# First layers of two MLPs as 2x2 block products with seven multiplications, with split weights kept in DRAM

## The chip, the core and the metric

The kernel runs on one core of one Trainium2 chip. The metric is the device time of one execution in microseconds (us). Three runs of the kernel before took 1066.23, 1067.85 and 1067.91 us: median 1067.85.

## What is computed

Linear attention over 4 batches x 8 heads x 576 tokens with head size 64, then two MLPs over all 2304 tokens with 512 features, all in float32:

```python
proj = x @ w_phi; proj = proj - max(abs(proj)); phi(x) = [exp(proj), exp(-proj)]
attn = phi(q) @ (phi(k).T @ v) / (phi(q) @ sum(phi(k)) + 1e-6)      # per head
x = attn as 2304 x 512
x = relu(x @ w_in)**2 @ w_out                                       # 512 -> 2048 -> 512
out = (sigmoid(x @ w_gate) * (x @ w_val)) @ w_out2                  # 512 -> 1536 -> 512
```

## The kernel before

Five engines run one instruction stream each, and every dependence is a semaphore wait written by hand (`wait_ge`, `then_inc`); each engine works through its own stream strictly in order. TensorE (PE) multiplies, ScalarE (ACT) and VectorE (DVE) work on the results, GpSimd (POOL) helps, SyncE (SP) issues all DMAs.

**Split operands.** A float32 operand is held as two float32r parts: the top part is a cast by ACT, and the rest (operand minus top) is a subtraction. A product is the sum of three matmuls, `TERMS = ((0, 0), (0, 1), (1, 0))` (L349): top x top, top x rest, rest x top. Each operand of every MLP matmul is split this way: x by ACT (L615) and DVE (L833), weights by ACT (L621, L625, L702) and POOL (L181, L186, L243), hidden values by ACT (L636, L725) and DVE (L839, L870).

**Attention.** 8 units (half a batch each). PE projects, transposes and weighs; DVE shifts by the row maximum, and takes reciprocals of the denominators (`invert`, L797, three per group of heads); ACT takes exponentials and copies numerators (`copy_num`, L556); POOL splits q and k and divides (`divide`, L192), which writes x. The last unit has its own call on each engine (PE L448, ACT L670, DVE L831), and into it the first preparations for the MLP are placed.

**First MLP.** Six blocks of 384 tokens, 16 chunks of 128 hidden values each. Per chunk PE does `up` (L454: 4 parts of the 512 features x 3 terms = 12 matmuls of 384 columns) and, two chunks later, `down1` (L465: 12 matmuls). y_ps collects all 16 chunks of a block in four PSUM banks, and ACT copies it to x at the block's end. ACT takes relu, DVE squares. The split weights of all 16 chunks stay in SBUF (w1, w2); they are loaded and split chunk by chunk during the first block.

**Second MLP.** Six blocks of 384 tokens, 12 chunks: `up` for gate (12 matmuls), `up` for val (12), `down2` (L487: 9 matmuls of 512 columns) into three banks. Its weights (w3) overlay those of the first MLP, so their loading and splitting starts when the first MLP has used its own: POOL L243 to L249, SP L322 to L337.

The order around the change is thus set by the engines' hand-written queues alone: what stands in front of an instruction in its engine's stream is waited for, whether it is needed or not.

Of the kernel before, what the change touches and what calls it, by code (L numbers as in the profile page):

```python
# [5 lines left out]
ALU = mybir.AluOpType  # L6
# [7 lines left out]
P = 128  # L14
# [3 lines left out]
def linear_attention_then_two_mlps(nc, q_t, k_t, v_n, w_phi, w_in, w_out, w_gate, w_val, w_out2, out):  # L18
# [4 lines left out]

    UNITS, _, ROWS = q_t.shape
# [5 lines left out]
    DM = w_out.shape[2]  # L30
    KC = DM // P
    C1 = w_in.shape[0]
    C2 = w_gate.shape[0]
    BLK = 384
    BLOCKS = TOKENS // BLK
    PIECE = 192
    PPB = SEQ // PIECE
    SUBS = BLK // P
# [6 lines left out]
    assert 2 * D == P and DF == P and TILES == 9 and KC == 4 and BLK == 2 * PIECE and DM == 512  # L45

    with ExitStack() as ctx:
        def sem(name):
            return ctx.enter_context(nc.semaphore(name))

        x = ctx.enter_context(nc.sbuf_tensor("x", [P, TOKENS // PIECE, KC, PIECE], F32))
        x_batch = x[:].rearrange("p (b r) k s -> p b r k s", r=PPB)
        x_block = x[:].rearrange("p (t r) k s -> p t r k s", r=2)
        out_rows = x[:].rearrange("p (t r) k s -> p t (r k s)", r=2).rearrange("p t (s n) -> p t s n", s=SUBS)

        x_split = ctx.enter_context(nc.sbuf_tensor("x_split", [P, 2, KC, 2, PIECE], F32R))  # L60

        stage = ctx.enter_context(nc.sbuf_tensor("stage", [P, 3, 512], F32))


        with ExitStack() as sub:
# [6 lines left out]


            k_in = sb("k_in", [P, 2, ROWS])
            q_in = sb("q_in", [P, 2, ROWS])
            k_split = sb("k_split", [P, 2, ROWS], F32R)
            q_split = sb("q_split", [P, 2, ROWS], F32R)

            k_feat = sb("k_feat", [P, 2, TILES, 2, 2, DF])


# [3 lines left out]

            kv = sb("kv", [P, 2, 2, 2, 2, 3 * D])

# [7 lines left out]
            q_feat = sb("q_feat", [P, 2, 2, ROWS])  # L95


# [6 lines left out]
        with ExitStack() as sub:  # L104
            w1 = sub.enter_context(nc.sbuf_tensor("w1", [P, C1, 2, KC * P], F32R))
            w2 = sub.enter_context(nc.sbuf_tensor("w2", [P, C1, 2, DM], F32R))
            relu = sub.enter_context(nc.sbuf_tensor("relu", [P, 2, BLK], F32))
            sq = sub.enter_context(nc.sbuf_tensor("sq", [P, 2, BLK], F32))
            sq_split = sub.enter_context(nc.sbuf_tensor("sq_split", [P, 2, 2, BLK], F32R))

            sub.enter_context(nc.sbuf_tensor("gap", [P, 2048], F32))
            stage_b = sub.enter_context(nc.sbuf_tensor("stage_b", [P, 512], F32))
            h_ps = sub.enter_context(nc.psum_tensor("h_ps", [P, 2, 512], F32))
            y_ps = sub.enter_context(nc.psum_tensor("y_ps", [P, KC, 512], F32))

        w3_stage = [stage, out_rows[:, 0]]
        w3 = ctx.enter_context(nc.sbuf_tensor("w3", [P, C2, 3, 2, 512], F32R))  # L120
        gated = ctx.enter_context(nc.sbuf_tensor("gated", [P, 2, BLK], F32))
        gated_split = ctx.enter_context(nc.sbuf_tensor("gated_split", [P, 2, 2, BLK], F32R))

        gate_ps = ctx.enter_context(nc.psum_tensor("gate_ps", [P, 2, 512], F32))
        out_ps = ctx.enter_context(nc.psum_tensor("out_ps", [P, KC, 512], F32))
        val_ps = ctx.enter_context(nc.psum_tensor("val_ps", [P, 2, 512], F32))


# [12 lines left out]
        x_hi, x_lo = sem("x_hi"), sem("x_lo")  # L141
        w1_landed = [sem(f"w1_landed{i}") for i in range(2)]
        w2_landed = [sem(f"w2_landed{i}") for i in range(2)]
        w3_landed = [[sem(f"w3_landed{i}_{s}") for s in range(2)] for i in range(3)]
# [28 lines left out]
        def _(pool):  # L173
# [7 lines left out]
            def w1_rest(c, s):  # L181
                pool.wait_ge(w1_hi, c + 1)
                nc.gpsimd.tensor_tensor(w1[:, c, 1, :], stage[:, s, :], w1[:, c, 0, :].bitcast(F32),
                                        ALU.subtract).then_inc(w1_lo, 1)
# [740 lines left out]
```

## Time and profile before

| what | value |
|---|---|
| runs, median of 3 | 1067.85 us (1066.23 to 1067.91) |
| profiled execution, first to last instruction (span) | 1067.0 us |
| median of the runs minus that span | 0.85 us |
| instructions | 16929 |
| attention (to the first MLP matmul) | 0 to 209.4 us |
| first MLP | 209.4 to about 609 us |
| second MLP | about 609 to 1064 us |
| DMA moved | 37.06 MB, mean 35 GB/s |

The profile lists one execution. Busy time is the time in which an engine works on instructions; a matmul's weight load (PEld) overlaps the matmul before it. L numbers are lines of the kernel before. A wait is put down to the instruction that ended it. Clock 1.00 is TensorE's full granted clock, 2.4 GHz; its other level is 1.2 GHz.

### The profile page before, as it was taken

What the parts mean: (1) busy time and instruction counts of PE and PEld (TensorE: products, weight loads), DVE (VectorE), ACT (ScalarE), POOL (GpSimd) and SP (SyncE); (2) the same over time, 40 slices, a digit from 0 to 9 for tenths busy, and PEclk for the clock granted to TensorE, in tenths of its full rate; (3) what the DMA queues carried; (4) which work ended last, traced back from release to release, by engine and by line L of the source; (5) the groups of instructions that cost most, each with busy time, mean ns of one, the idle gap of its engine ahead of it and who ended that gap; (6) DMA issues with size and microseconds to landing.
All of it is one profiled execution on the core that took longest, in us unless ns stands there. A gap on an engine that the chain in (4) does not pass through costs nothing.

```text
span 1067.0 us, 16929 instructions
## 1 busy us (share of the span) xinstructions
PE 1053.3 (99%) x6216; PEld 1021.1 (96%) x6216; DVE 383.0 (36%) x599; ACT 400.3 (38%) x833; POOL 163.7 (15%) x144
## 2 busy tenths in 40 slices
PE   6999999999999999999999999999999999999998
PEld 6999999999999999999999989999999999999997
DVE  5688788852323323233232321221211211212111
ACT  4777777754323223232242344311211211212211
POOL 4333333386000000000000165300000000000000
PEclk8999999999999999999999999999999999999999
DMA  6222220143000000000000054100000000000000
GB/s 180 68 67 77 77 79 29 30 139 109 30 0 0 0 0 0 0 0 0 0 0 0 18 169 130 40 0 0 29 0 0 29 0 0 29 0 0 30 0 29
DMA packets 34613, 37.06 MB, mean 35 GB/s; under 512 B 21152, under 2 KB 21664, under 8 KB 34592
## 3 DMA queue, kind: packets, MB, share of 16 engines
q1 hardware_dynamic: 34592, 36.78, 11.5%
q8 instruction: 13, 0.21, 0.1%
q14 instruction: 8, 0.07, 0.0%
HBM read 32.05 MB, written 4.72 MB: 34 GB/s over the span
## 4 chain that ended last, share of the span: by engine, by line
PE 97%; DMA 1%; DVE 1%; ACT 0%; SPq 0%; issue 0%; POOL 0%; DVEq 0%; POOLq 0%; ACTq 0%
PE h_ps L459 19%; PE y_ps L470 18%; PE gate_ps L459 14%; PE out_ps L497 14%; PE val_ps L459 14%; PE kv_ps L377 6%; PE num_ps L406 6%; PE proj_ps L363 5%; PE q_tr_ps L388 2%; DMA q_in<-q_t 1%; DVE x_split L836 0%; DMA x<-w_gate 0%; SPq L268 0%; DVE k_shift L792 0%; ACT q_split L531 0%
## 5 line engine op out<-in xcount | busy, mean ns | idle before, releaser
L459 PE MATMUL h_ps<-x_split,w 128*128 128x384 f32 x1152 | 213.6, 334 | 0.0
L470 PE MATMUL y_ps<-sq_split,w 128*128 128x384 f32 x1152 | 213.2, 334 | 0.0
L459 PEld LDWEIGHTS h_ps<-x_split,w 128*128 128x128 f32 x1152 | 200.8, 188 | 0.4 <-issue 0.4
L470 PEld LDWEIGHTS y_ps<-sq_split,w 128*128 128x128 f32 x1152 | 200.9, 188 | 0.0
L459 PE MATMUL gate_ps<-x_split,w 128*128 128x384 f32 x864 | 164.1, 338 | 2.0 <-POOL w L248 2.0
L459 PE MATMUL val_ps<-x_split,w 128*128 128x384 f32 x864 | 162.0, 335 | 0.0
L459 PEld LDWEIGHTS gate_ps<-x_split,w 128*128 128x128 f32 x864 | 153.9, 189 | 7.6 <-POOL w L248 2.3
L497 PE MATMUL out_ps<-w,gated_split 128*128 128x512 f32 x648 | 159.1, 392 | 0.0
L459 PEld LDWEIGHTS val_ps<-x_split,w 128*128 128x128 f32 x864 | 151.6, 189 | 0.0
L497 PEld LDWEIGHTS out_ps<-w,gated_split 128*128 128x128 f32 x648 | 120.7, 188 | 22.5
L729 ACT CAST gated_split<-gated 128x384 fp32r<-128x384 f32 x72 | 37.0, 514 | 236.9 <-PE out_ps L497 211.9
L873 DVE TENSOR_TENSOR gated<-val_ps,gated 128x384 f32<-128x384 f32 x72 | 40.2, 558 | 231.4 <-PE val_ps L459 227.6
L841 DVE TENSOR_TENSOR sq<-relu 128x384 f32<-128x384 f32 x96 | 56.8, 592 | 141.4 <-ACT relu L633 141.4
L843 DVE TENSOR_TENSOR sq_split<-sq,sq_split 128x384 fp32r<-128x384 f32 x96 | 55.9, 582 | 128.2 <-ACT sq_split L641 128.2
L641 ACT CAST sq_split<-sq 128x384 fp32r<-128x384 f32 x96 | 49.3, 514 | 131.9 <-PE y_ps L470 118.8
L633 ACT ACTIVATE relu<-h_ps 128x384 f32<-128x384 f32 x96 | 47.3, 493 | 129.4 <-PE h_ps L459 128.8
L875 DVE TENSOR_TENSOR gated_split<-gated,gated_split 128x384 fp32r<-128x384 f32 x72 | 41.2, 572 | 127.5 <-ACT gated_split L729 127.5
L248 POOL TENSOR_TENSOR w<-stage,w 128x512 f32 x18 | 23.4, 1310 | 349.6 <-ACT w L704 349.6
L722 ACT ACTIVATE gated<-gate_ps 128x384 f32<-128x384 f32 x72 | 35.5, 493 | 98.9 <-PE gate_ps L459 98.9
L377 PE MATMUL kv_ps<-v_one,k_feat 128*128 128x130 f32 x576 | 70.9, 278 | 0.0
L406 PE MATMUL num_ps<-q_feat,kv 128*128 128x192 f32 x384 | 68.2, 327 | 0.3
L377 PEld LDWEIGHTS kv_ps<-v_one,k_feat 128*128 128x128 f32 x576 | 68.3, 194 | 0.0
(51 smaller groups left out, 815.8 us busy)
## 6 DMA issues: line engine op xcount, KB each, us to landing
q_in<-q_t SPq DMA_DIRECT2D x8, 576.0 KB, 3.8
out<-x SPq DMA_DIRECT2D x18, 256.0 KB, 2.1
v_one<-v_n SPq DMA_DIRECT2D x32, 128.0 KB, 2.4
stage<-w_in SPq DMA_DIRECT2D x16, 256.0 KB, 2.6
k_in<-k_t SPq DMA_DIRECT2D x7, 576.0 KB, 3.7
stage<-w_out SPq DMA_DIRECT2D x14, 256.0 KB, 2.5
stage_b<-w_out SPq DMA_DIRECT2D x8, 256.0 KB, 2.7
stage<-w_gate SPq DMA_DIRECT2D x6, 256.0 KB, 2.8
```

The source lines that it names most:

```text
L363: mm = nc.tensor.matmul(proj_ps[:, slot, 2 * (t % 2):2 * (t % 2) + 2, :], src[:, a, t * P:(t + 1) * P], w_diag_split[:, b, :], start=n == ...
L377: mm = nc.tensor.matmul(kv_ps[:, sign, 0:2 * D + 2], k_feat[:, s, t, g, sign], v_one[:, s, g, t], start=t == 0, stop=t == TILES - 1)
L406: mm = nc.tensor.matmul(num_ps[:, h % 2, r, 0:PIECE], stationary[:, sign, :], q_feat[:, g, sign, at:at + PIECE], start=sign == 0, stop=sig ...
L459: mm = nc.tensor.matmul(acc, wt, x_split[:, b, k], start=k == 0 and n == 0, stop=k == KC - 1 and n == 2)
L470: mm = nc.tensor.matmul(y_ps[:, d, 0:BLK], w2[:, c, a, d * P:(d + 1) * P], sq_split[:, c % 2, b, :], start=c == 0 and n == 0, stop=c == C1 ...
L497: mm = nc.tensor.matmul(out_ps[:, s, :], gated_split[:, c % 2, a, s * P:(s + 1) * P], w3[:, c, 2, b, :], start=c == 0 and n == 0, stop=c = ...
L633: nc.scalar.activation(relu[:, s], h_ps[:, s, 0:BLK], ACT.Relu).then_inc(relu_done, 1)
L641: nc.scalar.copy(sq_split[:, s, 0, :], sq[:, s]).then_inc(sq_hi, 1)
L841: nc.vector.tensor_tensor(sq[:, s], relu[:, s], relu[:, s], ALU.mult).then_inc(sq_done, 1)
L843: nc.vector.tensor_tensor(sq_split[:, s, 1, :], sq[:, s], sq_split[:, s, 0, :].bitcast(F32), ALU.subtract).then_inc(sq_lo, 1)
L873: nc.vector.tensor_tensor(gated[:, s], val_ps[:, s, 0:BLK], gated[:, s], ALU.mult).then_inc(gated_done, 1)
L875: nc.vector.tensor_tensor(gated_split[:, s, 1, :], gated[:, s], gated_split[:, s, 0, :].bitcast(F32), ALU.subtract).then_inc(gated_lo, 1)
```

## The change

**Block products.** Blocks have 768 tokens (3 per MLP). In a first layer the 512 features, the 768 tokens and a pair of chunks (256 hidden values) are halved each, and the 2x2 by 2x2 product of blocks is formed with seven products instead of eight. Each product is 2 parts of the features x 3 terms = 6 matmuls of 384 columns; a pair (`unit`) is 42. The seven left operands are three blocks of the weights and four sums or differences of blocks (s_raw, by POOL); the seven right operands are three blocks of x and four differences (x_diff, by DVE), of which two share a buffer at a time. The results land in PSUM banks A, B and D. ACT copies product 1 out of bank A (`copy_s1`) before product 4 accumulates there, and DVE forms the four output tiles with five additions (`combine`). The first MLP has 24 units; the second has 36 (gate and val alternate).

**Second layers.** The output of a second layer is no longer collected in PSUM over a block: each pair's result goes through one of two y_ps banks and DVE adds it to x (`sum_up`), 8 results of 6 matmuls a pair in the first MLP, 6 in the second.

**Weights.** The split weights are not kept in SBUF. In an MLP's first block they are prepared (POOL sums and subtracts, ACT casts), used, and stored to DRAM (`keep_up`, `keep_dn`); in the other two blocks they are read from there, three buffers for units (1.84 MB each), two for second layers (1.05 MB). a_raw has two buffers, s_raw and d_raw have one.

**Splitting x.** x_ops holds the seven split right operands once. At a block's end ACT writes the tops as the last unit's products finish, POOL the rests (`x_rest`). For the very first block DVE takes the rests (`x0_rest`), within the last attention unit. relu and square are ACT's, and MLP loops are written out instead of looped.

The diff, cut to its core:

```diff
-    BLK = 384
+    TB = 768
+    HALF = TB // 2
+        x_diff = ctx.enter_context(nc.sbuf_tensor("x_diff", [P, 2, 2, HALF], F32))
+        x_ops = ctx.enter_context(nc.sbuf_tensor("x_ops", [P, OPS, 2, 2, HALF], F32R))
+        def steps():
+            for blk in range(2 * NB):
...
+                for p in range(n):
+                    for u in units_of(q0 + p):
+                        yield "up", u, q0 + p
+                    if p >= 1:
+                        yield "down", q0 + p - 1, q0 + p - 1
+                yield "down", q0 + n - 1, q0 + n - 1
...
         @block.gpsimd
+            def block_sums(n):
...
+                nc.gpsimd.tensor_tensor(s_raw[:, 0, :], a21, a22, ALU.add).then_inc(s_set, 1)
+                nc.gpsimd.tensor_tensor(s_raw[:, 2, :], a11, a21, ALU.subtract).then_inc(s_set, 1)
...
+                nc.gpsimd.tensor_tensor(s_raw[:, 1, :], s_raw[:, 0, :], a11, ALU.subtract).then_inc(s_set, 1)
...
+                nc.gpsimd.tensor_tensor(s_raw[:, 3, :], a12, s_raw[:, 1, :], ALU.subtract).then_inc(s_set, 1)
+            def blocks_rest(u):
...
+                nc.gpsimd.tensor_tensor(up_w[u % 3][:, 1, 0:3, :], a_raw[:, n % 2, 0:3, :], ...
+            def sums_rest(u):
...
+                nc.gpsimd.tensor_tensor(up_w[u % 3][:, 1, 3:7, :], s_raw[:], ...
             for g in range(2):
                 divide(UNITS - 2, g, BATCHES - 1, 0)
+            blocks_rest(0)
+            pool.wait_ge(kv_done, 2 * UNITS)
+            block_sums(0)
+            sums_rest(0)
+            dn_rest(0)
             divide(UNITS - 1, 0, BATCHES - 1, 1)
+            block_sums(1)
+            blocks_rest(1)
+            sums_rest(1)
             divide(UNITS - 1, 1, BATCHES - 1, 1)
+            block_sums(2)
+            blocks_rest(2)
+            sums_rest(2)
+            dn_rest(1)
+            for kind, n, q in steps():
...
+                if kind == "up":
+                    if n == last_unit(blk) and blk + 1 < 2 * NB:
+                        for i in range(OPS):
+                            x_rest(blk + 1, i)
+                    if n + 3 < US and prepared_up(n + 3) is not None:
+                        block_sums(prepared_up(n + 3))
+                        blocks_rest(n + 3)
+                        sums_rest(n + 3)
+                elif n + 2 < QS and prepared_dn(n + 2) is not None:
+                    dn_rest(n + 2)
         @block.sync
+                        keep_up(n + 3)
+                        if prepared_up(n + 3) + 2 < PREP_UP:
+                            load_blocks(prepared_up(n + 3) + 2)
...
+                            keep_dn(n + 2)
+                            if prepared_dn(n + 2) + 1 < PREP_DN:
+                                load_rows(prepared_dn(n + 2) + 1)
         @block.tensor
+            PRODUCTS = ((0, bank_a), (4, bank_b), (3, bank_d), (1, bank_a), (5, bank_b), (6, bank_d), (2, bank_b))
+            def up(u, q):
...
+                    if i == 3:
+                        pe.wait_ge(s1_copied, u + 1)
+                    if i >= 4:
+                        pe.wait_ge(sum_set, 5 * u + i - 3)
+                    for k in range(2):
+                        for m, (wp, xp) in enumerate(TERMS):
+                            mm = nc.tensor.matmul(bank[u % 2], up_w[u % 3][:, wp, a, k * P:(k + 1) * P],
+                                                  x_ops[:, i, xp, k, :], ...
+            def down(q):
...
+                for n in range(YN if q < Q2 else ON):
+                    o = y_before(q) + n
+                    if o >= 2:
+                        pe.wait_ge(y_summed, o - 1)
...
         @block.scalar
+            def prepare_after(kind, n):
+                if kind == "up" and n + 3 < US and prepared_up(n + 3) is not None:
+                    blocks_top(n + 3)
+                    sums_top(n + 3)
+                if kind == "down" and n + 2 < QS and prepared_dn(n + 2) is not None:
+                    dn_top(n + 2)
...
+            unit(UNITS - 1, 1, lambda h: copy_num(UNITS - 2, h), prepare_ops, prepare_x)
             copy_num(UNITS - 1, 1)
+            act.wait_ge(kv_done, 2 * UNITS)
+            sums_top(0)
+            x_top(0, 4)
+            dn_top(0)
             copy_num(UNITS - 1, 2)
+            x_top(0, 5)
+            x_top(0, 6)
             copy_num(UNITS - 1, 3)
+            blocks_top(1)
+            sums_top(1)
+            copy_s1(0)
+            for kind, n, q in steps():
...
+                if kind == "up" and n == 0:
+                    relu_first(0)
+                    square(0, 0)
+                    g_top(0, 0)
+                    blocks_top(2)
+                    sums_top(2)
+                    dn_top(1)
+                elif kind == "up" and q < Q2:
+                    copy_s1(n)
...
+                    relu_first(n)
+                    square(n, 0)
+                    g_top(q, 0)
+                    if ends:
+                        x_top(blk + 1, 0)
+                        x_top(blk + 1, 1)
...
+                        sigmoid_first(n)
+                        sigmoid_rest(n)
...
+                    prepare_after(kind, n)
         @block.vector
+            unit(UNITS - 1, lambda g, r: invert(UNITS - 2, g, r), prepare_ops)
+            x0_rest(3)
+            differ(0, 2)
             for r in range(PPB):
                 invert(UNITS - 1, 0, r)
+            x0_rest(4)
+            x0_rest(5)
+            differ(0, 3)
+            x0_rest(6)
...
+                    if n == 0:
+                        for r in range(PPB):
+                            invert(UNITS - 1, 1, r)
...
+                    for i in range(results):
+                        if late and p >= 0 and i == results // 2:
+                            g_rest(q + 1, 0)
+                        if late and i == results - 2:
+                            g_rest(q + 1, 1)
+                        sum_up(q, i)
+                    if blk + 1 < 2 * NB and p == pairs - 3:
+                        differ(blk + 1, 0)
+                        differ(blk + 1, 1)
+                    if blk + 1 < 2 * NB and p == pairs - 2:
+                        differ(blk + 1, 2)
+                        differ(blk + 1, 3)
```

In the last unit of attention, `prepare_ops` gives ACT x_top(0) to x_top(3) behind the q_exp of that unit, and DVE differ(0, 0), differ(0, 1) and x0_rest(0) to x0_rest(2), the latter three between the second and the third reciprocal of `invert(UNITS - 2, 1, ...)`.

## Rows read from the trace of the kernel before

**Rows 1.** The page, part 1: busy time of each engine.
```profile
PE 1053.3 (99%) x6216; PEld 1021.1 (96%) x6216; DVE 383.0 (36%) x599; ACT 400.3 (38%) x833; POOL 163.7 (15%) x144
```

**Rows 2.** Windows: stretch, length, each engine's busy us, clock, DMA share, GB/s.
```profile
210.00:230.00 20.00, 19.95 (x116) 19.64 (x115) 15.96 (x15) 11.53 (x23) 17.97 (x13) 1.00 0.42 128
230.00:276.00 46.00, 46.00 (x267) 46.00 (x266) 13.73 (x26) 22.46 (x45) 24.49 (x19) 1.00 0.38 111
276.00:409.00 133.00, 133.00 (x769) 133.00 (x768) 39.60 (x72) 39.18 (x81) 0.00 (x0) 1.00 0.00 0
...
616.00:640.00 24.00, 24.00 (x122) 22.91 (x121) 5.18 (x8) 9.63 (x19) 16.31 (x13) 0.93 0.50 157
```

**Rows 3.** The chain that ended last, in order of time: start, us, what.
```profile
276.59 6.24 PE h_ps L459 x36
...
682.26 6.16 PE out_ps L497 x27
688.42 2.10 PE gate_ps L459 x12
...
763.49 2.10 PE gate_ps L459 x12
```

**Rows 4.** Timeline where the MLPs meet: start, us, instruction, what it waited for.
```profile
606.75 3.98 DVE L836 TENSOR_TENSOR x_split<-x,x_split 128x384 fp32r<-128x384 f32 x4 [0.38 <-ACT x_split L619]
...
609.23 2.35 PE L459 MATMUL gate_ps<-x_split,w 128*128 128x384 f32 x12
...
610.79 0.47 PEld L459 LDWEIGHTS gate_ps<-x_split,w 128*128 128x128 f32 x3 [0.15 <-DVE x_split L836]
```

**Rows 5.** Groups by line and shape: count, busy us, mean ns, idle before.
```profile
L641 ACT CAST sq_split<-sq 128x384 fp32r<-128x384 f32 x96 | 49.3, 514 | 131.9 <-PE y_ps L470 118.8 <-DVE sq L841 13.1
...
L873 DVE TENSOR_TENSOR gated<-val_ps,gated 128x384 f32<-128x384 f32 x72 | 40.2, 558 | 231.4 <-PE val_ps L459 227.6 <-ACT gated L722 3.8
...
L203 POOL TENSOR_TENSOR k_split<-k_in,k_split 128x384 fp32r<-128x384 f32 x24 | 24.0, 1002 | 18.0 <-ACT k_split L531 18.0
...
L248 POOL TENSOR_TENSOR w<-stage,w 128x512 f32 x18 | 23.4, 1310 | 349.6 <-ACT w L704 349.6
...
L792 DVE TENSOR_TENSOR k_shift<-proj_ps,row_max 128x512 f32<-128x512 f32 x32 | 22.1, 692 | 4.4 <-ACT k_feat L539 1.3
...
L195 POOL TENSOR_TENSOR x<-num,den 128x576 f32 x12 | 16.9, 1412 | 56.1 <-DVE den L799 56.1
...
L704 ACT CAST w<-stage 128x512 f32 x12 | 7.4, 615 | 0.0
```

**Rows 6.** Timeline of a second MLP's chunk, gate to val.
```profile
1055.18 2.09 PEld L459 LDWEIGHTS val_ps<-x_split,w 128*128 128x128 f32 x12
1055.35 2.24 PE L459 MATMUL val_ps<-x_split,w 128*128 128x384 f32 x12
1055.63 0.49 ACT L722 ACTIVATE gated<-gate_ps 128x384 f32<-128x384 f32 x1 [1.67 <-PE gate_ps L459]
```

**Rows 7.** DVE's groups in 200:230, POOL at work beside them.
```profile
L843 DVE TENSOR_TENSOR sq_split<-sq,sq_split 128x384 fp32r<-128x384 f32 x5 | 5.1, 1016 | 2.9 <-ACT sq_split L641 2.9
```

**Rows 8.** DVE's groups in 230:276.
```profile
L843 DVE TENSOR_TENSOR sq_split<-sq,sq_split 128x384 fp32r<-128x384 f32 x11 | 6.1, 559 | 17.0 <-ACT sq_split L641 17.0
```

**Rows 9.** Timeline of the last attention unit and the first MLP's start.
```profile
198.40 3.78 DVE L799 RECIPROCAL den<-den 128x192 f32<-128x192 f32 x3 [3.11 <-ACT den L561]
199.05 0.87 ACT L550 ACTIVATE q_feat<-q_tr_ps 128x384 f32<-128x384 f32 x2
...
200.65 0.90 ACT L550 ACTIVATE q_feat<-q_tr_ps 128x384 f32<-128x384 f32 x2
...
202.25 1.59 POOL L195 TENSOR_TENSOR x<-num,den 128x576 f32<-128x576 f32 x1 [8.07 <-DVE den L799]
...
209.42 6.86 PE L459 MATMUL h_ps<-x_split,w 128*128 128x384 f32 x36
```

**Rows 10.** DMA issues: count, KB each, median us to landing.
```profile
stage<-w_in SPq DMA_DIRECT2D x16, 256.0 KB, 2.6
```

More of the change, by code:

```diff
@@ new lines, in dn_stores, with dn_loads, home_up, home_dn @@
+        def dn_stores(q):
+            return sum(prepared_dn(n) is not None for n in range(q % 2, q + 1, 2))
+        def dn_loads(q):
+            return sum(prepared_dn(n) is None for n in range(q % 2, q + 1, 2))
+        def home_up(u):
+            return u % PAIRS[0] if u < U2 else U2 + (u - U2) % (2 * PAIRS[1])
+        def home_dn(q):
+            return q % PAIRS[0] if q < Q2 else Q2 + (q - Q2) % PAIRS[1]
+        def y_before(q):
+            return YN * q if q <= Q2 else YN * Q2 + ON * (q - Q2)
@@ L519, in _ @@
+            for kind, n, q in steps():
+                if kind == "up":
+                    up(n, q)
+                else:
+                    down(n)
         @block.scalar
@@ new lines, in sums_top, with dn_top @@
+            def sums_top(u):
+                n = prepared_up(u)
+                act.wait_ge(s_set, 4 * n + 4)
+                nc.scalar.copy(up_w[u % 3][:, 0, 3:7, :], s_raw[:]).then_inc(up_hi, 1)
+            def dn_top(q):
+                n = prepared_dn(q)
+                act.wait_ge(d_landed, 16 * (n + 1))
+                if q >= 2:
+                    act.wait_ge(y_done, y_before(q - 1))
+                    if prepared_dn(q - 2) is not None:
+                        act.wait_ge(dn_stored[q % 2], 16 * dn_stores(q - 2))
+                nc.scalar.copy(dn_w[:, q % 2, 0], d_raw[:]).then_inc(dn_hi, 1)
@@ L765, in _, with hid_free @@
[L765 to L774 removed]
+            def hid_free(u):
+                v = u - 4
+                if v < 0:
+                    return
+                if v >= U2 and (v - U2) % 2 == 0:
+                    act.wait_ge(gated_set, 2 * ((v - U2) // 2) + 2)
+                else:
+                    act.wait_ge(g_lo, 2 * (v if v < U2 else Q2 + (v - U2) // 2) + 2)
@@ new lines, in _ @@
+            for kind, n, q in steps():
+                blk, p, pairs = block_of(q)
+                if kind == "up" and q < Q2:
+                    combine(n, 0)
+                    combine(n, 1)
+                    if p == 1:
+                        g_rest(q - 1, 0)
+                    combine(n, 2)
+                    combine(n, 3)
+                    if p == 1:
+                        g_rest(q - 1, 1)
+                    combine(n, 4)
+                    if n == 0:
+                        for r in range(PPB):
+                            invert(UNITS - 1, 1, r)
+                elif kind == "up":
+                    gates = (n - U2) % 2 == 0
+                    combine(n, 0)
+                    combine(n, 1)
+                    if p == 1 and gates:
+                        g_rest(q - 1, 0)
+                    combine(n, 2)
+                    if not gates:
+                        gate_first(n)
+                    combine(n, 3)
+                    if p == 1 and gates:
+                        g_rest(q - 1, 1)
+                    combine(n, 4)
+                    if not gates:
+                        gate(n, 0)
+                        gate(n, 1)
+                else:
+                    late = p + 1 < pairs
+                    results = YN if q < Q2 else ON
+                    for i in range(results):
[10 more added lines that the diff above has]
+                        differ(blk + 1, 3)
```

750 lines of the change are left out of this document (399 added, 351 removed).

## Prediction

> **What bounds the kernel now.** The page first: TensorE is busy for 99% of the span, DVE, ACT and POOL for 36, 38 and 15% [rows 1]. The windows then say that this is a steady bound and no average over stages: in 230:276 and 276:409 PE is busy for 46.00 of 46.00 and 133.00 of 133.00 us, and the POOL work and 111 GB/s of DMA beside it in the first of these slow nothing [rows 2]. The chain of waits gives the unit prices: 36 matmuls of 384 columns take 6.24 us, 0.1733 each; 27 of 512 take 6.16, 0.228 each [rows 3]. Two losses are to be seen. The second block of the second MLP starts at 688.42 and the third at 763.49, 75.07 us later [rows 3], but the first starts at 609.23 [rows 4] and so takes 79.2: 4.1 us go where the MLPs meet. The clock fell there as well: 0.93 of full over the 24 us of 616:640 [rows 2], which is 3.4 us at the lower level of 1.2 GHz and costs 1.7. So only TensorE's work counts today, and the question is what the change uncovers.
>
> **What it removes.** A pair of chunks over 768 tokens takes 48 matmuls of 384 columns in a first layer and will take 42. With 24 + 36 units that is 60 x 6 = 360 fewer, x 0.1733 = 62.4 us [rows 3]. The second layers keep their 1152 and 648. The first weights of the second MLP are prepared during the first MLP, so the 4.1 us go too; what is late there next is priced below. 1067.0 - 62.4 - 4.1 = 1000.5 us is the span if all the rest is covered.
>
> **Prices of the new instructions.** POOL takes 1002, 1310 and 1412 ns for 384, 512 and 576 columns [rows 5], about 2.2 ns a column; estimates from that are 0.72 us for 256, 1.86 for 768 and 2.42 for 1024. So one unit's weights cost POOL 2.9 (block_sums, four of 256), 1.86 (blocks_rest) and 2.42 (sums_rest), and a pair's second-layer weights 2.42 (dn_rest). ACT takes 514 ns for 384 and 615 for 512 [rows 5]: 0.82 for 768, 1.02 for 1024. DVE takes 558 for 384 with a PSUM input and 692 for 512 [rows 5]: 0.96 for 768. A consumer starts 0.28 us after PE's last issue of a group (1055.35 to 1055.63) [rows 6]. PE's weight load follows DVE's end by 0.06 (606.75 + 3.98, 610.79) [rows 4], and a matmul its weight load by 0.17 (1055.18, 1055.35) [rows 6].
>
> **POOL in DVE's way.** DVE's subtraction with both inputs in SBUF has a mean of 1016 ns in 200:230, where POOL works nearly without a break [rows 7], and 559 in 230:276 [rows 8]; its product with an input in PSUM has 558 over the whole run [rows 5]. I take it that one waits for the other's whole instruction, so a g_rest behind a 768-column x_rest waits up to 1.86. The Trainium skill has the same rule (SBUF — State Buffer, section "Who interferes with whom": a DVE instruction with two SBUF inputs and a GpSimd instruction that reads SBUF exclude each other, while one with a single SBUF input is free). Were the two merely sharing, at a factor of 1016/559, the held places below would cost 0.5 us less each.
>
> **Start, +36.5 us (33 to 40).** The weights of units 0 to 3 go through POOL's one queue while PE has nothing else to do. (1) divide of unit 6: DVE's third reciprocal now stands behind x0_rest(2), which needs ACT's x_top(2). ACT from 199.05: 1.60 to the next q_exp (200.65), then x_top 0.82, q_exp 0.90, x_top 0.82, q_exp 0.87, x_top 0.82, so 204.9; then 0.96, a reciprocal 1.3 (three took 3.78 from 198.40) and the divide 1.5 (1.59 from 202.25) [rows 9]: 208.7 instead of 203.8. (2) From there in queue order to copy_s1(0): blocks_rest 1.86, block_sums 2.9, sums_top 1.02, sums_rest 2.42, dn_rest 2.42, divide 1.5, block_sums(1) 2.9, sums_top(1) 1.02, the copy 0.5 = 16.5, so 225.2. PE begins the MLP at 209.4 [rows 9] and needs that copy for its fourth product, at 212.5: 12.7 us. Six DVE subtractions of 0.96 come between POOL's instructions and add 0 to 5.8; I take 3. (3) After unit 0: last combine 0.84, three reciprocals 3.9, divide 1.5, block_sums(2) 2.9, blocks_rest 1.86, sums_rest 2.42, dn_rest(1) 2.42, block_sums(3) 2.9, sums_top(3) 1.02, copy_s1(1) 0.5 = 20.3, for ACT's queue has sums_top(3) ahead of copy_s1(1), and behind that copy stand DVE's combines and PE's fourth product. PE wants it 3.1 us after unit 0: 17.4 with the restart. (4) Two cold returns of 1.7 [rows 2]: 3.4.
>
> **Second layers of the first MLP, +16.0 (0 to 16).** y_ps has two banks; a result is 6 x 0.1733 = 1.04 us of PE, and DVE adds it in 0.56, with two g_rest of 0.96 on the way. The fourth sum ends 4.16 + 0.28 + 0.56 = 5.0 after the layer's start, g_rest 5.96, the fifth sum 6.55; PE goes on at 6.8, where it wanted 6.24: 0.6 in 14 layers, 8.4. In four layers of the first block POOL has begun blocks_rest at 4.4 (behind ACT's relu, squares and tops) and g_rest ends at 7.3: 1.9 each, 7.6. Nothing of it is left if the engines fall apart in time as in [rows 8], hence the end at 0.
>
> **Ends of blocks, +7.6 (3 to 8) in the first MLP and +8.8 (3 to 9) in the second.** x_ops is single, so in the last two second layers POOL runs seven x_rest of 1.86 and DVE two g_rest and two differ between them. From the last unit's end: x_rest(1) runs from 3.8 to 5.7, g_rest ends 6.7, PE's seventh result starts at 7.5, not 6.24; the second g_rest waits for x_rest(2) and ends 9.5, the last layer starts at 10.35, not 8.3; differ(2) waits for x_rest(3), differ(3) ends 13.4, and the layer ends at 20.4, not 16.6: 3.8, at two ends. The same steps in the second MLP (8.2 us a layer): 4.4, at two ends.
>
> **Between the MLPs, +15.8 (10 to 25).** The same 3.8; then copy_s1(24) stands in ACT's queue behind dn_top(25). The seventh x_rest ends 19.0 after unit 23; then block_sums(26) 2.9, blocks_rest, sums_rest and dn_rest(24) 6.7, SP's store and the load into the single d_raw 3.0 (a 256 KB load takes 2.6 [rows 10]), dn_top 1.02 and the copy 0.5: 33.1. PE wants it at 20.4 + 3.1 = 23.5: 10.3 with the restart, and 1.7 cold. If the load queues behind two kept blocks (2.9 MB at 111/0.38 = 292 GB/s [rows 2]), 10 more: the upper end.
>
> **First block of the second MLP, +11.9 (6 to 12).** After a gate unit ACT does sigmoid_rest (to 1.7), blocks_top 0.82, sums_top 1.02, the copy 0.5: 4.05, where PE wants it at 3.1; with the restart 1.2, five times, and 1.7 once. Three second layers meet POOL, 1.4 each. **Its other second layers, +7 (0 to 7):** the gate product ends 2.4 after the val unit, the first sum is 0.6 late: 0.7 x 10.
>
> Beside this, ACT's squares and sigmoids and the reads of kept weights (4.7 MB in 22.8 us, 207 GB/s, against 292) are covered by PE; without that cover they are the second rival. The tail is as before.
>
> 1000.5 + 36.5 + 16.0 + 16.4 + 15.8 + 11.9 + 7 = 1104.1. The median of the runs lies 0.85 above the profiled span: **1105**.
>
> **Rivals.** *Preparation stays covered (faster).* Place: POOL's chain ahead of copy_s1 of units 0, 1 and 24. If POOL's new widths cost about 1.04 ns a column, as DVE's do, the chains shrink by 14 us at the start and 9 between the MLPs, and holds and block ends by some 27: 1055. It decides from about that price on, near half of the rows'. For it: no 256- or 1024-column instruction is in the trace. Against: the three widths that are lie on one line [rows 5]. *Kept weights come late (far slower).* At 150 GB/s a pair's 4.7 MB take 31.5 us against some 25: 6.5 x 12 = 78, 1183. Against: 292 GB/s at full share [rows 2]. *No lock.* Start -3, first MLP -5, ends -12, second MLP -3, hand-over half hidden -8: 1074. *Not what it says.* If a matmul took 1/7 longer in the new order, 62.4 us more: 1167. Nothing in [rows 2] moves that rate.
>
> **Numbers.** My sum 0.61 (own range 1080 to 1122), no lock 0.13, covered 0.18, late weights or no saving 0.08. A measurement here tells 0.2% (2.1 us) from no change, as the runs lie within 0.16%. Faster 0.19 (covered and a little of no lock), same 0.03, slower 0.78. The range 1050 to 1124 takes in my sum, no lock and covered, and leaves the late weights out.
>
> **What would show it.** Right: some 360 matmuls fewer at 0.173 us; PE's longest waits on ACT's copy of the first product, of 12 to 16, 17 and 10 us, with a lower clock behind each; POOL's 1024 columns near 2.4 us; g_rest well over 0.96 in the first blocks; short waits of PE on DVE's sums in every pair. Wrong: a PE that never waits on ACT in its first 60 us of the MLPs, waits on DMA in the later blocks, or another matmul price.

## The result and the profile after

The kernel after takes **1094.61 us** (median of 4 runs, 1094.08 to 1095.6) against 1067.88 before (4 runs, 1066.23 to 1068.65): ratio **1.0258**, 95% interval 1.0241 to 1.0274. It is slower by 26.7 us, although it does 360 matmuls less. The profiled execution has a span of 1092.9.

The page of the kernel after, part 1, answers to [rows 1]:

```profile
PE 1009.9 (92%) x5856; PEld 961.0 (88%) x5856; DVE 678.7 (62%) x984; ACT 446.1 (41%) x752; POOL 330.6 (30%) x245
```

TensorE has 6216 - 5856 = 360 matmuls less and is busy 43.4 us less (the lower clock of some stretches is in that), but its share fell from 99 to 92%. DVE went from 383 to 679 us, POOL from 164 to 331. What TensorE waits for tells where the span went (waits of PE in the kernel after: line, releaser, us in total, times, longest):

```profile
PE ab_ps L609 <- ACT hid L815: 23.6, 3, 15.7
PE a_ps L609 <- ACT hid L815: 18.5, 6, 16.2
PE y_ps L630 <- DVE x L1052: 11.8, 14, 1.6
...
PE y_ps L634 <- DVE x L1052: 5.2, 8, 0.9
PE ab_ps L609 <- POOL up_w L309: 4.2, 1, 4.2
```

L815 is `copy_s1`. Three of the waits for it, two at the start and one where the MLPs meet, are 6.87 + 16.18 + 15.72 = 38.8 of the 63.3 us in these rows. The others are many short waits on DVE's sums, and one on POOL. There is no wait of PE on a DMA. PE's timeline shows the three, and the one on POOL, with the matmuls behind each; the first row is the first matmul of the MLPs:

```profile
211.30 1.35 PE L609 MATMUL ab_ps<-x_ops,up_w 128*128 128x384 f32 x6
...
216.89 2.29 PE L609 MATMUL ab_ps<-x_ops,up_w 128*128 128x384 f32 x6 [4.24 <-POOL up_w L309]
...
227.97 4.18 PE L609 MATMUL ab_ps<-x_ops,up_w 128*128 128x384 f32 x12 [6.87 <-ACT hid L815]
...
253.88 2.29 PE L609 MATMUL a_ps<-x_ops,up_w 128*128 128x384 f32 x6 [16.18 <-ACT hid L815]
...
261.57 6.51 PE L630 MATMUL y_ps<-g_split,dn_w 128*128 128x384 f32 x36 [0.43 <-issue]
...
643.04 2.24 PE L609 MATMUL ab_ps<-x_ops,up_w 128*128 128x384 f32 x12
645.12 1.21 PE L609 MATMUL d_ps<-x_ops,up_w 128*128 128x384 f32 x6
662.05 4.18 PE L609 MATMUL ab_ps<-x_ops,up_w 128*128 128x384 f32 x12 [15.72 <-ACT hid L815]
```

Beside the wait, each stop costs again: 12 matmuls that take 2.24 us otherwise take 4.18 behind it. The windows of the kernel after (columns as in [rows 2]) say why, and that in the MLPs it happens in the two stretches that hold these stops:

```profile
209.00:262.00 53.00, 24.88 (x99) 23.49 (x100) 23.99 (x22) 22.00 (x31) 40.73 (x32) 0.68 0.59 224
262.00:623.90 361.90, 349.29 (x1980) 342.00 (x1980) 221.39 (x339) 149.21 (x207) 86.72 (x52) 1.00 0.53 193
623.90:668.20 44.30, 26.93 (x139) 25.70 (x139) 16.56 (x25) 15.03 (x20) 28.53 (x19) 0.81 0.36 133
668.20:1090.00 421.80, 410.47 (x2120) 374.47 (x2118) 255.37 (x382) 106.25 (x159) 102.47 (x68) 1.00 0.57 208
```

The granted clock is 0.68 and 0.81 there, a mixture of the two levels (1.2 and 2.4 GHz), and 1.00 in the rest of the MLPs. What held the third copy is in ACT's timeline between the MLPs:

```profile
645.60 1.04 ACT L761 CAST dn_w<-d_raw 128x1024 fp32r<-128x1024 f32 x1
660.48 1.04 ACT L761 CAST dn_w<-d_raw 128x1024 fp32r<-128x1024 f32 x1 [13.84 <-DMA d_raw<-w_out]
661.43 0.47 ACT L815 COPY hid<-ab_ps 128x384 f32<-128x384 f32 x1
```

The copy that TensorE wanted at 646.3 (its last issue before the stop, 645.12 + 1.21) stands behind `dn_top(25)`, whose rows TensorE needs only at 718.68, 72 us later, and that waits for a load of 512 KB.

### The profile page after: what moved, and what is told of

It is laid out like the page before. It is cut to its first block, busy times and chain, and to the rows that moved or that the text cites. A ratio compares the mean times of both kernels' runs of the same rounds, so it can differ in the third digit from the quotient of the medians.

```text
span 1092.9 us, 15661 instructions
## 1 busy us (share of the span) xinstructions
PE 1009.9 (92%) x5856; PEld 961.0 (88%) x5856; DVE 678.7 (62%) x984; ACT 446.1 (41%) x752; POOL 330.6 (30%) x245
## 3 DMA queue, kind: packets, MB, share of 16 engines
HBM read 134.81 MB, written 56.10 MB: 175 GB/s over the span
## 4 chain that ended last, share of the span: by engine, by line
PE 81%; issue 6%; DVE 5%; POOL 4%; ACT 2%; DMA 1%; SPq 0%; DVEq 0%; ACTq 0%; POOLq 0%
PE y_ps L630 15%; PE bd_ps L609 13%; PE ab_ps L609 13%; PE y_ps L634 12%; PE kv_ps L502 6%; PE a_ps L609 6%; PE d_ps L609 5%; PE num_ps L531 5%; PE proj_ps L488 4%; DVE x L1052 1%; DVE g_split L1035 1%; PE q_tr_ps L513 1%; DVE x_diff L990 1%; DMA d_raw<-w_out 1%; POOL up_w L309 1%
## 5 line engine op out<-in xcount | busy, mean ns | idle before, releaser
L630 PE MATMUL y_ps<-g_split,dn_w 128*128 128x384 f32 x1152 | 209.8, 337 | 13.8 <-DVE x L1052 11.8
L630 PEld LDWEIGHTS y_ps<-g_split,dn_w 128*128 128x128 f32 x1152 | 199.0, 188 | 22.0 <-DVE x L1052 16.8
L609 PE MATMUL ab_ps<-x_ops,up_w 128*128 128x384 f32 x900 | 176.6, 342 | 29.7 <-ACT hid L815 23.6
L1052 DVE TENSOR_TENSOR x<-y_ps,x 128x384 f32<-128x384 f32 (+1 forms) x258 | 152.8, 600 | 77.6 <-PE y_ps L630 50.5
L609 PEld LDWEIGHTS ab_ps<-x_ops,up_w 128*128 128x128 f32 x900 | 161.6, 192 | 32.9 <-issue 23.4
L609 PE MATMUL bd_ps<-x_ops,up_w 128*128 128x384 f32 x900 | 167.7, 337 | 0.9 <-DVE hid L1030 0.9
L634 PE MATMUL y_ps<-dn_w,g_split 128*128 128x512 f32 x648 | 155.3, 395 | 5.8 <-DVE x L1052 5.2
L609 PEld LDWEIGHTS bd_ps<-x_ops,up_w 128*128 128x128 f32 x900 | 158.9, 190 | 1.2 <-DVE hid L1030 1.2
L634 PEld LDWEIGHTS y_ps<-dn_w,g_split 128*128 128x128 f32 x648 | 119.5, 188 | 37.7 <-DVE x L1052 9.3
L1035 DVE TENSOR_TENSOR g_split<-hid,g_split 128x768 fp32r<-128x768 f32 x84 | 113.8, 1354 | 0.0
```

Of the source, the lines that this page charges most:

```text
L609: mm = nc.tensor.matmul(bank[u % 2], up_w[u % 3][:, wp, a, k * P:(k + 1) * P], x_ops[:, i, xp, k, :], start=i < 3 and k == 0 and m == 0, s ...
L630: mm = nc.tensor.matmul(y_ps[:, o % 2, 0:HALF], dn_w[:, q % 2, wp, c, n % KC * P:(n % KC + 1) * P], g, start=c == 0 and m == 0, stop=c == ...
L634: mm = nc.tensor.matmul(y_ps[:, o % 2, :], g, dn_w[:, q % 2, gp, c, :], start=c == 0 and m == 0, stop=c == 1 and m == 2)
L1035: nc.vector.tensor_tensor(g_split[:, q % 2, 1, 2 * j:2 * j + 2, :], hid[:, u % 4, 2 * j:2 * j + 2, :], g_split[:, q % 2, 0, 2 * j:2 * j + ...
L1052: nc.vector.tensor_tensor(to, of, to, ALU.add).then_inc(y_summed, 1)
```

## Experiments

A ratio is always to the kernel before, measured beside the version in question; it took 1067.5 to 1067.8 us there.

**The copies first.** ACT's `copy_s1(0)` goes ahead of `blocks_top(1)` and `sums_top(1)`; the preparation due after units 0 to 2 is issued after the next unit; `dn_top(25)` and `dn_rest(25)` go behind the sums of unit 27.

```diff
+            copy_s1(0)
             blocks_top(1)
             sums_top(1)
-            copy_s1(0)
...
                     g_top(0, 0)
-                    blocks_top(2)
-                    sums_top(2)
-                    dn_top(1)
...
+                if kind == "up":
+                    if n == 1:
+                        blocks_top(2)
+                        sums_top(2)
+                        dn_top(1)
+                    for step in late:
+                        prepare_after(*step)
+                    late = []
+                if n < 3:
+                    late.append((kind, n))
```

> Theory (the two long stops of TensorE are made by the order of ScalarE's queue: the copy of the first product stands behind roundings that wait for GpSimd and for a load, which TensorE doesn't need yet): the stops of 6.9 and 16.2 us at the start and of 15.7 us between the MLPs shrink to 1 or 2 us each, the first second layer starts at about 243 instead of 261.6, the first unit of the second MLP takes about 10 us instead of 25.2, and the time falls by 28 to 36 us, to 1059 to 1067. Rival (GpSimd has too little time for the preparation, whatever the order): the copies come early, but TensorE then waits for the sums of blocks themselves in the next units, with up_w from GpSimd named as what ended the wait, and the time stays above 1080.

Measured: 1079.66 us, ratio to before 1.011 (1.0085 to 1.0135). The three stops went: the first second layer starts at 238.85, and unit 24 takes 8.4 us (635.93 to 644.29). But only 15 of the 28 to 36 us were gained. PE's timeline shows new stops, two units and four units on, and in the second MLP:

```profile
255.27 4.21 PE L611 MATMUL ab_ps<-x_ops,up_w 128*128 128x384 f32 x12 [3.69 <-ACT hid L817]
...
296.23 4.21 PE L611 MATMUL ab_ps<-x_ops,up_w 128*128 128x384 f32 x12 [3.66 <-ACT hid L817]
...
662.58 4.21 PE L611 MATMUL ab_ps<-x_ops,up_w 128*128 128x384 f32 x12 [6.61 <-ACT hid L817]
```

So the time came out next to the rival's "above 1080" (the runs go from 1076.55 to 1080.79), and the waits where the theory has them: on ACT's copy, none of them on `up_w` from POOL beyond the 4.3 us at the start. ACT's timeline of this kernel has the cause of the first:

```profile
253.79 1.04 ACT L754 CAST up_w<-s_raw 128x1024 fp32r<-128x1024 f32 x1 [8.35 <-POOL s_raw L298]
254.74 0.47 ACT L817 COPY hid<-ab_ps 128x384 f32<-128x384 f32 x1
```

Again a copy stands behind a `sums_top` that waits for POOL. Moving three places was not enough; the rule had to be "no rounding that waits for POOL between a unit's start and its copy".

**The same rule everywhere.** ACT issues `blocks_top(n + 3)` at a unit's end and `sums_top` only behind the next unit's copy; POOL and SP follow in the same order, POOL's `blocks_rest(0)` goes ahead of its divisions, `dn_rest(0)` behind `sums_rest(1)`, `x_top(0, 6)` behind `sums_top(1)`, and SP loads rows ahead of the store of the last ones.

```diff
                 elif kind == "up" and q < Q2:
                     copy_s1(n)
+                    after_copy(n)
...
-                    prepare_after(kind, n)
+                at_end(kind, n)
...
+            def after_copy(n):
+                if 2 <= n <= 6:
+                    sums_top(n + 1)
+                if 5 <= n <= 7:
+                    dn_top(n)
+                if n >= PAIRS[0] and n + 2 < US and prepared_up(n + 2) is not None:
+                    sums_top(n + 2)
+                if n == U2 + 1:
+                    dn_top(Q2 + 1)
...
```

> Every rounding of sums, which waits for GpSimd, is issued by ScalarE only behind the next copy of a first product; GpSimd and the queue of transfers follow in the same order, GpSimd's first low part goes ahead of its divisions, and the rows for the second layer are loaded ahead of the store of the last ones. Theory (the first rearrangement only moved the stops, to the third, fifth and twenty-seventh unit, where a copy again stood behind such a rounding; each stop of 3.7 us there cost some 3 more at the lower clock): no stop of over 2.5 us behind ScalarE is left after the start, the first second layer begins at 234 to 238, and the time is 1045 to 1055, below the kernel before. Rival (GpSimd's throughput is the limit): TensorE then waits for up_w from GpSimd, and the time stays at 1070 or more.

Measured: **1058.27** us, 0.9918 (0.9902 to 0.9935): 0.8% below the kernel before, 36.3 us below the kernel after. The rival is out: PE's wait on `up_w` is 2.5 us in all. After the start, one stop of PE behind ACT is over 2.5 us (3.88) where none was expected, and the start keeps one of 6.87 behind DVE. The first second layer started at 241.62, not at 234 to 238, and the time is 3 us above its range:

```profile
226.83 2.26 PE L626 MATMUL ab_ps<-x_ops,up_w 128*128 128x384 f32 x6 [6.87 <-DVE hid L1070]
...
654.80 1.47 PE L626 MATMUL a_ps<-x_ops,up_w 128*128 128x384 f32 x6 [3.88 <-ACT hid L830]
...
223.18 3.04 DVE L1036 TENSOR_TENSOR x_ops<-x_diff,x_ops 128x768 fp32r<-128x768 f32 x1 [3.92 <-ACT x_ops L791]
...
652.81 0.84 ACT L869 ACTIVATE hid<-hid 128x768 f32<-128x768 f32 x1 [2.84 <-DVE hid L1070]
654.28 0.47 ACT L830 COPY hid<-a_ps 128x384 f32<-128x384 f32 x1
```

The first is queue order on another engine: DVE makes `x0_rest(6)` ahead of `combine(0, 0)`, and that rest (the row at 223.18) waits 3.92 us for a cast, `x_top(0, 6)`, that this very edit had put behind `sums_top(1)`. The second is queue order on ACT: the copy stands behind a sigmoid, which waits 2.84 us for DVE.

**Two more.** Both stops of the last version are taken on, in that version: `x_top(0, 6)` goes back ahead of `sums_top(1)`, the first two combines go ahead of `x0_rest(6)`, and the sigmoid goes behind the next unit's copy.

```diff
             copy_s1(0)
             blocks_top(1)
+            x_top(0, 6)
             sums_top(1)
-            x_top(0, 6)
...
             x0_rest(5)
+            combine(0, 0)
+            combine(0, 1)
             differ(0, 3)
             x0_rest(6)
...
                     copy_s1(n)
+                    if (n - U2) % 2 == 0 and p == 1:
+                        g_top(q - 1, 1)
                     after_copy(n)
```

> The two stops that the last order left (6.9 us at the start, where VectorE makes a low part before it takes up the first product; 3.9 us in the first block of the second MLP, where a copy stands behind a sigmoid that waits for VectorE) are taken away by moving VectorE's first two additions ahead of that low part, and ScalarE's second rounding of the gated values ahead of the rounding of sums. Theory (stops are queue order): both fall below 2 us, the granted clock comes back earlier there, and the time falls by 6 to 12 us, to 1046 to 1053. Rival (something else is late at the same moment, so that another wait takes their place): 1056 or more.

Measured: **1049.17** us, 0.9838 (0.9819 to 0.9856), the fastest version, 45.4 us below the kernel after with the same arithmetic. Both stops are gone, PE waits for ACT's copies 0.2 us in all, and the mean granted clock is 0.995, as before the change (0.975 after it). PE's longer waits in the MLPs are these:

```profile
PE y_ps L647 <- DVE x L1095: 14.2, 14, 2.8
PE y_ps L651 <- DVE x L1095: 5.5, 8, 1.0
...
PE y_ps L651 <- DVE x L1092: 2.9, 1, 2.9
PE ab_ps L626 <- POOL up_w L309: 2.5, 1, 2.5
```

All but the last are waits for DVE's sums and copies out of PSUM, the second part of the loss.

**POOL's preparation on one column**, in the kernel after. All four parts are cut so: `block_sums`, `blocks_rest`, `sums_rest` and `dn_rest`; the cut below shows one. So it leaves out not only the low parts of the later weights but most of their sums of blocks as well.

```diff
+                c = slice(0, 256 if n < 3 else 1)
-                nc.gpsimd.tensor_tensor(up_w[u % 3][:, 1, 3:7, :], s_raw[:],
+                nc.gpsimd.tensor_tensor(up_w[u % 3][:, 1, 3:7, c], s_raw[:, :, c],
...
```

> From the fourth first-layer unit and the third second-layer pair on, GpSimd's preparation instructions work on one column instead of 256 (the low parts of those weights are then not computed, so later units multiply by old low parts; counts of instructions, waits and transfers stay). Theory (the second layers beside the preparation are slow because GpSimd holds VectorE back): the four of the first MLP with 0.9 to 1.6 us more and the two at its end with 1.6 and 1.8 fall to 0.2 to 0.4, the first block of the second MLP loses most of its 11 us, the stop between the MLPs 5 to 8 us because its chain is shorter, and the start 2 us; the time falls by 20 to 28 us, to 1067 to 1075. Rival (those second layers are slow by the form of the sums, 384 tokens for 512): they stay at 9.9 us, only the chains shorten, and the time stays at 1082 to 1086.

Measured: 1074.41 us, 1.0068 (1.0049 to 1.0087), 20.2 less. In the kernel after, one second layer beside the preparation looks like this, DVE's timeline first, then POOL's and PE's:

```profile
296.51 0.56 DVE L1052 TENSOR_TENSOR x<-y_ps,x 128x384 f32<-128x384 f32 x1 [0.48 <-PE y_ps L630]
...
299.63 0.56 DVE L1052 TENSOR_TENSOR x<-y_ps,x 128x384 f32<-128x384 f32 x1 [0.48 <-PE y_ps L630]
300.10 2.34 DVE L1035 TENSOR_TENSOR g_split<-hid,g_split 128x768 fp32r<-128x768 f32 x1
302.37 1.01 DVE L1052 TENSOR_TENSOR x<-y_ps,x 128x384 f32<-128x384 f32 x2
303.30 2.20 DVE L1035 TENSOR_TENSOR g_split<-hid,g_split 128x768 fp32r<-128x768 f32 x1
...
299.78 1.84 POOL L303 TENSOR_TENSOR up_w<-a_raw,up_w 128x768 fp32r<-128x768 f32 x1 [5.14 <-ACT up_w L747]
301.58 3.10 POOL L309 TENSOR_TENSOR up_w<-s_raw,up_w 128x1024 fp32r<-128x1024 f32 x1
...
295.27 6.41 PE L630 MATMUL y_ps<-g_split,dn_w 128*128 128x384 f32 x36
302.96 2.35 PE L630 MATMUL y_ps<-g_split,dn_w 128*128 128x384 f32 x12 [1.29 <-DVE x L1052]
```

and with POOL's work on one column, DVE's timeline of the same layer:

```profile
296.28 0.56 DVE L1057 TENSOR_TENSOR x<-y_ps,x 128x384 f32<-128x384 f32 x1 [0.48 <-PE y_ps L635]
296.75 0.95 DVE L1040 TENSOR_TENSOR g_split<-hid,g_split 128x768 fp32r<-128x768 f32 x1
297.62 0.55 DVE L1057 TENSOR_TENSOR x<-y_ps,x 128x384 f32<-128x384 f32 x1
...
298.84 0.95 DVE L1040 TENSOR_TENSOR g_split<-hid,g_split 128x768 fp32r<-128x768 f32 x1
```

`g_rest` takes 0.95 instead of 2.34 and 2.20, the sums behind it come in time, and PE's 1.29 us wait there is gone. The layers of the first MLP run without it, as the theory has it. But this kernel also shortened the chains (the stops fell from 16.18 to 14.04 and from 15.72 to 10.97), so it alone doesn't price the lock. Of the expectation's parts the start fell by 1.3 us (2 expected) and the stop between the MLPs by 4.75, just under its 5 to 8. The first block of the second MLP should have lost most of its 11.0 us and kept 5.9.

**The same on top of the fastest order**, where little of a chain is left to shorten (the edit of the last experiment applied to the version of 1049.17 us).

> The same order, and from the fourth first-layer unit and the third second-layer pair on GpSimd's preparation works on one column instead of 256 (those low parts are not computed). With no long stop left that its chain could shorten, the difference to the run beside it is what GpSimd's instructions cost VectorE at the second layers: theory, six second layers of the first MLP by 1.0 to 1.6 us each and those of the first block of the second MLP by 1 us each, 10 to 15 us in all. Rival (it was the chain alone): below 5 us.

Measured: 1031.92 us, 0.9669 (0.9651 to 0.9688). That is 1049.17 - 1031.92 = **17.2 us**, more than the 10 to 15 expected. Layer by layer the two profiles give 8.3 of it in six second layers of the first MLP that meet the preparation (1.4 each), 6.2 in the first block of the second MLP and 2.7 at the end of the first MLP's first block. The first two, 14.5 us, lie where POOL's preparation meets DVE's work, and are within the expectation. The 2.7 are a chain that was still there: in the fastest version `dn_top(7)` waits for its rows, ACT's cast for the next block stands behind it, and POOL's `x_rest` starts 3.1 us into the layer, where it starts 1.9 into it here:

```profile
334.20 1.05 ACT L778 CAST dn_w<-d_raw 128x1024 fp32r<-128x1024 f32 x1 [4.10 <-DMA d_raw<-w_out]
...
338.72 1.85 POOL L323 TENSOR_TENSOR x_ops<-x,x_ops 128x768 fp32r<-128x768 f32 x1 [0.97 <-ACT x_ops L791]
```

Of the two waits of 2.8 and 2.9 in the list above, gone here too, the first belongs to that chain and the second to POOL's hold. The rival is out.

**Small `x_rest`**, in the kernel after.

```diff
-                nc.gpsimd.tensor_tensor(x_ops[:, i, 1], src, x_ops[:, i, 0].bitcast(F32),
+                nc.gpsimd.tensor_tensor(x_ops[:, i, 1, :, 0:1], src[:, :, 0:1], x_ops[:, i, 0, :, 0:1].bitcast(F32),
```

> The seven low parts of the token operands that GpSimd makes at each end of a block are cut to two columns of 768 (so the blocks after the first multiply by mostly old low parts). Theory (the ends of blocks cost 2.5 and 3.1 us each because these instructions hold VectorE back while it adds up a second layer): each of the four ends falls to 0.3 to 0.8 us, that between the MLPs too, and GpSimd begins the sums of the first unit of the second MLP 3 to 5 us earlier, which shortens the stop there by as much; the time falls by 12 to 17 us, to 1078 to 1083. Rival (the ends are the differences that VectorE itself makes, four of 768 columns in two second layers): they keep 2 us or more each and the time stays above 1087.

Measured: 1080.94 us, 1.0129 (1.0111 to 1.0147), 13.7 less, within the theory's range. The parts are a little different: from the first matmul of the last two second layers to that of the next block it takes 17.89 us in the first MLP (362.33 to 380.22) and 17.22 in the second (784.16 to 801.38), where the kernel after takes 19.16 and 19.55. So 1.3 and 2.3 us an end are POOL's, and 0.9 and 0.6 stay over two layers that meet nothing (2 x 8.49 and 2 x 8.32). What stays is in the place of the rival, DVE's own differences; no run takes those away. Between the MLPs the stop fell from 15.72 to 11.96.

**Rows ahead of the store**, in the kernel after.

```diff
-                            keep_dn(n + 2)
                             if prepared_dn(n + 2) + 1 < PREP_DN:
                                 load_rows(prepared_dn(n + 2) + 1)
+                            keep_dn(n + 2)
```

> Theory (the 9 us of the load of the next rows between the MLPs are its place in the queue behind the store of the kept rows, 1 MB): with the load issued ahead of the store it lands in 4 to 6 us, the stop between the MLPs falls from 15.7 to 11 to 13, and the time to 1089 to 1092; nothing else moves. Rival (the load is slow by itself, or for the store of the first layer's weights, which was issued before both): it lands in 8 to 9 us again and the time stays at 1094 to 1095.

Measured: 1092.95 us, 1.0247 (1.0228 to 1.0266), whose interval overlaps that of the kernel after: between the theory's 1089 to 1092 and the rival's 1094 to 1095. The load landed in 8.2 us instead of 9.1, the stop fell from 15.72 to 14.43. That is the rival's 8 to 9 for the load: it still stands behind the 1.8 MB store of `up_w` and a 0.5 MB load, issued 2 us ahead of it. The fastest version shows both cases. Its SP timeline:

```profile
619.81 0.33 SPq L415 DMA_DIRECT2D d_raw<-w_out  x1
...
634.16 0.32 SPq L419 DMA_DIRECT2D up_kept<-up_w  x1
634.52 0.43 SPq L410 DMA_DIRECT2D a_raw<-w_val  x1
636.85 0.33 SPq L415 DMA_DIRECT2D d_raw<-w_out  x1
```

and its DMA issues in 619:626 and in 634:646 (KB each, us to landing):

```profile
d_raw<-w_out SPq DMA_DIRECT2D x1, 512.0 KB, 4.3
...
d_raw<-w_out SPq DMA_DIRECT2D x1, 512.0 KB, 7.7
```

The same 512 KB land in 4.3 us with no transfer issued shortly ahead and in 7.7 with a store and a load 2.7 us ahead. So the load is not slow by itself; that the transfers in flight ahead of it make it so fits all four loads (4.3, 7.7, 8.2, 9.1), but no run took the stores alone away.

**No loads of kept weights.**

```diff
-                    if prepared_up(n + 3) is None:
-                        load_up(n + 3)
-                    else:
+                    if prepared_up(n + 3) is not None:
...
-                    pe.wait_ge(up_landed[u % 3], 16 * up_loads(u))
```

> The 40 loads of kept first-layer weights and the 28 of kept second-layer weights are left out, and TensorE's waits for them (units that have no weights of their own multiply by whatever stands in the buffers). Theory (the kept weights are there long before they are used and their traffic costs the engines nothing): 1093 to 1096, as after the change. Rival (streaming 100 MB more costs time, by waits that the profile names otherwise or by slower instructions): below 1088.

Measured: 1093.73 us, 1.0245 (1.0227 to 1.0263), 0.9 below the kernel after and not to be told from it, with 103 MB less to read (32.05 MB for 134.81). So loading the kept weights back costs nothing that can be measured here; storing them, which this run still does, was not tried.

## Why the prediction held, and where it was wrong

The forecast, 1105 with 1050 to 1124, lies 10.4 us above the 1094.6 measured; the side and the mechanism are right. By its own terms, each measured as the time between first matmuls less the matmuls' own time (84 x 0.1733 = 14.6 for the first two units, 7.28 a unit, 8.32 and 8.21 a second layer):

| term | forecast | measured |
|---|---|---|
| start | 36.5 | 37.6 (261.57 - 209.42 - 14.6) |
| second layers of the first MLP | 16.0 | 14.1 |
| ends of blocks, first and second MLP | 7.6 and 8.8 | 5.0 and 6.2 (2.5 and 3.1 each) |
| between the MLPs | 15.8 | 20.4 (2.5 and 17.9) |
| first block of the second MLP | 11.9 | 11.0 |
| its other second layers | 7 | 1.5 |
| sum | 103.6 | 95.8 |

The span grew only 92.4 over the 1000.5, not 95.8. The MLPs of before took 854.6 us (209.42 to 1064) for 846.5 of matmuls at these prices: 8.1 more, of which the forecast took off 4.1, so that some 4 stayed in its floor. They are no waits, as PE idles only 2.0 us there, where the MLPs meet; what they are is not shown.

**The floor is right.** 5856 matmuls, and a unit that meets nothing takes its 42 x 0.1733. "Not what it says" is out.

**The start** came out near its sum, 37.6 for 36.5, and its chains end where they were put: the two copies at 227.8 and 253.8, for 228.2 (225.2 and 3 for DVE) and 254.4 (228.2, then 4.2 of matmuls, 1.7 of lower clock and the chain of 20.3). The waits behind them are 16.18 for 17.4, and 6.87 where "12 to 16" was to show the forecast right. That the sum came out is partly luck. PE began the MLP 1.9 us later than forecast (211.30), and waited 4.24 us for POOL's `sums_rest(0)` ahead of the second product, which no term has: both took from the copy's wait. And the lower clock cost 2.3 and 3.5 us instead of 1.7 twice (24 matmuls, 4.16 at the full clock, took 6.44 and 7.69). That the copies' place in the queue is a cause is shown by the first experiment, which brings the first second layer 22.7 us forward (261.57 to 238.85) by moving them and what is due with them; the order of all the queues takes away 45.4.

**POOL's prices** are near the estimates of 0.72, 1.86 and 2.42. By form, in the kernel after (count, busy, mean ns; the means hold DVE's delays, the shortest are 0.71 for 256, 1.80 for 768 and 2.33 for 1024):

```profile
L309 POOL TENSOR_TENSOR up_w<-s_raw,up_w 128x1024 fp32r<-128x1024 f32 x20 | 54.1, 2704 | 1.2 <-ACT up_w L752 1.2
...
L303 POOL TENSOR_TENSOR up_w<-a_raw,up_w 128x768 fp32r<-128x768 f32 x20 | 37.4, 1868 | 133.8 <-ACT up_w L747 133.8
...
L294 POOL TENSOR_TENSOR s_raw<-a_raw 128x256 f32<-128x256 f32 x20 | 14.6, 731 | 0.0
```

"Preparation stays covered" needed half of that, and is out.

**The lock** is as the forecast took it: while `g_rest` is held, it ends 0.82 us after POOL's 768-column instruction does (302.44 and 301.62 in the rows above), about its own length of 0.95. The Trainium skill says that the shared ports are locked exclusively and that the order of issue decides who blocks (SBUF — State Buffer, section "Who interferes with whom"). These rows agree, and show the other side of it: POOL's next instruction takes 3.10 where 2.33 is its length, so it waited for DVE in turn. "No lock" is out by some 14.5 us of the experiment on the fastest order.

**Hand-over, mis-sized.** "PE goes on at 6.8, where it wanted 6.24: 0.6 in 14 layers", and 0.7 in ten of the second MLP. It measures 0.18 a layer (8.49 to 8.52 for 8.32) and about 0.15. Two small prices were too high: DVE starts 0.20 us after the matmuls' issue ends, while the 0.28 in the sum was ACT's start [rows 6] (the layer above begins at 295.27, its first six matmuls take 1.04, and DVE's first sum starts at 296.51), and an instruction that follows another on DVE begins 0.08 before the other's end (297.62 for 296.75 + 0.95 in the rows of the small preparation). Together 15.4 were forecast, and 2.4 (the 12 layers 4, 5, 8 to 13 and 16 to 19, which meet no POOL) and 1.5 measured. That is 11.5 us too much, more than the 7.8 by which the whole sum is high; misses the other way hide the rest.

**Ends of blocks, too long by 1.3 each.** The same two small prices are in their steps, but no run shows how much of the 1.3 they are. The forecast had both places, POOL's `x_rest` and DVE's differences; the run with the small `x_rest` shows the first.

**Between the MLPs, too short.** "SP's store and the load into the single d_raw 3.0": the load took 9.1, so the stop was 15.7 rather than 10.3 (9.8 by the forecast's own terms: 33.1 - 23.5 and a restart of 0.2). The forecast had this as its upper end, and for the right cause: the load stood behind the stores of one unit's and one pair's new weights, 1.84 + 1.05 = 2.9 MB as it says, and behind a load of 0.5 MB. The price of 2.6 came from loads of half the size in a kernel that stores nothing but its output [rows 10].

**The first block of the second MLP, right in sum and in part by luck.** 11.0 were measured for 11.9. Five val units wait 3.8 for the forecast 6.0, the clock did not fall (1.7), and the second layers cost 3.4 for 4.2; units 26 and 34 cost 3.8 that no term has.

**Places it did not see.** At the end of the first MLP two second layers meet the preparation of units 24 and 25 (596.98 and 614.42, PE waits 1.29 and 1.56), and unit 7 waits 0.89 for `differ(1)`, which `dn_rest` holds. Units 9 and 17, ahead of second layers 8 and 16, lose 0.7 each, and in the layers that meet POOL in the first block 5.7 were measured for 7.6. Some 6 us that were not forecast so fill what the smaller hand-over left free in "second layers of the first MLP", so that term is right in sum and not in its parts.

"Kept weights come late" is out by the run without their loads.

## What to carry to other kernels

Where every engine works through a hand-written queue, an instruction that TensorE needs soon must not stand behind one that waits for a slower engine or a load and is needed later: the same arithmetic took 1094.6 or 1049.2 us by that order alone. Moving the worst places only shows the next ones (1079.7); write the rule down for the whole queue. And price a helper engine twice, for its own chain and for what it holds up on DVE: some 14 to 17 us here, in the fastest order.

## What the runs showed that was not expected

A stop of only some 3.7 us is paid nearly twice: in the first rearranged kernel 12 matmuls behind a wait of 3.69 took 4.21 us, where 12 take 2.24 at the full clock; the granted clock behind it was 0.50 (255.30 to 261.20), the lower level. Behind others it came later or not at all: in the second arrangement the first 6 matmuls after a stop of 3.88 took 1.47 and the next 18 took 4.77 instead of 3.28, and in the fastest a wait of 2.94 left the 24 behind it at 5.87 us, while one of 2.75 was followed by 36 in 8.08 where 6.4 is usual. What decides that is not settled here.
